# Spectral mixer with two MLPs: whole filters in SBUF, V spread on TensorE, and weights split in pieces in the first batch

## The edit

Filters of batch 0: held whole in SBUF (one tile of 14 items), loaded in two halves; the real part is no longer stored twice, so VectorE multiplies in four operations of 56 or 64 partitions instead of three, in all batches, and a filter load is four transfers instead of six. V: loaded once to 32 partitions, spread to 128 by seven TensorE products with the matrix of copies into two banks, rounded by ScalarE, the rest by VectorE. First MLP's weights: loaded during the frequency stage, split in eight pieces by ScalarE and GpSimd in its last eight items. Second MLP's weights: loaded in turn into the place of two token chunks, and split by VectorE in step 0, 256 columns at a time. Loads from a_scr run two items ahead at the start of an item, where it was three, and a_w has five slots where it had six.

```diff
-            nyquist = (-1.0) ** n2[:, 0]
-            fwd[0, :, 1, 0, 0] = nyquist
-            inv[0, 0, 0, 0], inv[1, 0, 0, 0] = 1, nyquist
+            inv[0, 0, 0, 0] = 1
+            both[0, :R, R] = both[0, R, Q:Q + R] = (-1.0) ** n2[:, 0]
...
-A_IN, A_OUT, A_FILTERS, A_W, A_DIRECT, A_CROSS, A_PARTS = 6, 4, 3, 6, 3, 2, 3
+A_IN, A_OUT, A_W, A_DIRECT, A_CROSS, A_PARTS = 6, 4, 5, 3, 2, 3
+HALVES = ((0, PAIRS // 2), (PAIRS // 2, PAIRS))
...
 def filter_loads(i):
-    return 6 if i else 13
-def filter_count(slots, n, first):
-    return 16 * sum(filter_loads(k % PAIRS) for k in range(first + (n - first) % slots, n + 1, slots))
+    return 4 if i else 7
+def filter_count(n):
+    return 16 * sum(filter_loads(k % PAIRS) for k in range(n % FILTERS, n + 1, FILTERS))
...
+            a_products = pre.sb("direct", [Q, A_DIRECT, 2 * D])
+            a_direct = [a_products[:, s, :] for s in range(A_DIRECT)]
+            u_raw = a_products[:P].rearrange("p s d -> p (s d)")[:, 0:H * RANK]
...
+            raw = pre.slots("raw", [128, D * FF // 128])
+            v_raw = pre.sb("v_raw", [RANK, N])
+            a_f, a_w = pre.sb("f", [Q, PAIRS, 2, D]), pre.slots("w", [Q, 2, W], n=A_W)
...
-        tokens = mem.slots("tokens", [128, NT, D], n=4)
+        chunks = mem.sb("chunks", [128, 4, NT * D])
+        tokens = [chunks[:, s, :].rearrange("p (i d) -> p i d", d=D) for s in range(4)]
+        late_raw = chunks[:, 2:4, :].rearrange("p s d -> p (s d)")
...
-            def load_filter(f, i, done):
+            by_r, by_i = (filt[0:R * H, :].rearrange("(p v) d -> p v d", v=R) for filt in (filt_r, filt_i))
+            def load_filter(f, first, end, done):
                 def one(dst, src):
                     sp.dma_start(dst, src).then_inc(done, 16)
-                by_r, by_i = (filt[0:R * H, :].rearrange("(p v) d -> p v d", v=R) for filt in (filt_r, filt_i))
-                for part, by_p, at in ((0, by_r, 0), (0, by_r, IM), (1, by_i, 0)):
-                    low, high = f[at:at + H, part], f[at + H:at + R, part]
-                    if i:
-                        one(low, by_p[:, 2 * i:2 * i + 2, :])
-                        one(high, by_p[:, R - 2 * i:R - 2 * i - 2:-1, :])
-                        continue
-                    one(high[:, 0:1], by_p[:, H:H + 1, :])
-                    one(high[:, 1:2], by_p[:, R - 1:R, :])
-                    if part == 0 and at == 0:
-                        one(low, by_p[:, 0:2, :])
-                        continue
-                    one(f[at + 1:at + H, part], by_p[1:H, 0:2, :])
-                    one(f[at:at + 1, part, 1, :], by_p[0:1, 1, :])
-                    one(f[at:at + 1, part, 0, :], signs if part else filt_r[N // 2:N // 2 + 1, :])
+                for by_p, at in ((by_r, 0), (by_i, IM)):
+                    low, high = f[at:at + H], f[at + H:at + R]
+                    if first == 0:
+                        one(high[:, 0, 0:1], by_p[:, H:H + 1, :])
+                        one(high[:, 0, 1:2], by_p[:, R - 1:R, :])
+                    one(low.rearrange("p i u d -> p (i u) d"), by_p[:, 2 * first:2 * end, :])
+                    if end > 1:
+                        start = max(first, 1)
+                        one(high[:, start - first:].rearrange("p i u d -> p (i u) d"),
+                            by_p[:, R - 2 * start:R - 2 * end:-1, :])
+                if first == 0:
+                    one(f[R:R + 1, 0, 0, :], filt_r[N // 2:N // 2 + 1, :])
...
+                def load_f(h):
+                    first, end = HALVES[h]
+                    load_filter(a_f[:, first:end], first, end, a_f_loaded[h])
+                def load_raw(m):
+                    matrix, k = ((w1_a, KB), (w2_a, M))[m]
+                    sp.dma_start(raw[m][:].rearrange("p (k n) -> p k n", k=k),
+                                 matrix.rearrange("(k p) n -> p k n", p=128)).then_inc(raw_loaded[m], 16)
...
                 for i in range(PAIRS):
                     if i + A_IN < PAIRS:
                         load_x(i + A_IN)
                     sp.wait_ge(columns_copied, i + 1)
                     sp.dma_start(a_columns[0][i], a_out[i % A_OUT][:]).then_inc(a_out_stored[i % A_OUT], 16)
-                    if i % 3 == 2 and i // 3 < A_FILTERS:
-                        load_w(i // 3)
-                        load_f(i // 3)
-                for k in range(4):
-                    sp.dma_start(v_raw[k * RANK:(k + 1) * RANK, :], V[:, 0:FULL]).then_inc(v_loaded, 16)
+                load_w(0)
+                sp.wait_ge(pads_cleared, 1)
+                load_f(0)
+                sp.dma_start(v_raw[:], V).then_inc(v_loaded, 16)
+                load_w(1)
                 sp.dma_start(gains[:], gain.rearrange("(k p) -> p k", p=128), allow_slow_non_contiguous=True).then_inc(gains_loaded, 16)
-                sp.wait_ge(tail_cleared, 1)
-                for k in range(4):
-                    for low in range(2):
-                        sp.dma_start(v_tail_in[k * RANK:(k + 1) * RANK, low, low * REST:(low + 1) * REST],
-                                     V[:, FULL:N]).then_inc(tail_loaded, 16)
                 all_stored(PAIRS)
-                for i in range(A_FILTERS):
+                for i in range(2):
                     load_a(i)
                 for i in range(PAIRS):
                     n = PAIRS + i
-                    if i + A_FILTERS < PAIRS:
-                        load_w(i + A_FILTERS)
-                        load_a(i + A_FILTERS)
-                        load_f(i + A_FILTERS)
-                    if i == PAIRS - 3:
-                        for m, (matrix, k) in enumerate(((w1_a, KB), (w2_a, M), (w1_b, KB), (w2_b, M))):
-                            sp.dma_start(raw[m][:].rearrange("p (k n) -> p k n", k=k),
-                                         matrix.rearrange("(k p) n -> p k n", p=128)).then_inc(raw_loaded[m], 16)
+                    if i + 2 < PAIRS:
+                        load_w(i + 2)
+                        load_a(i + 2)
+                    if i == 0:
+                        load_f(1)
+                    if i == 4:
+                        sp.wait_ge(tail_cleared, 2)
+                        load_raw(0)
+                    if i == 8:
+                        load_raw(1)
                     sp.wait_ge(c_copied, i + 1)
...
+            def load_late(m):
+                matrix, k = ((w1_b, KB), (w2_b, M))[m]
+                wait(sp, late_split, M * m)
+                sp.dma_start(late_raw.rearrange("p (k n) -> p k n", k=k),
+                             matrix.rearrange("(k p) n -> p k n", p=128)).then_inc(raw_loaded[2 + m], 16)
             first_batch()
-            sp.wait_ge(matrix_split, 4)
             load_tokens(0)
+            sp.wait_ge(matrix_split, 8)
+            load_late(0)
             for g in range(-4, 0):
                 transform(g)
             for t in range(CHUNKS + 1):
                 for p in range(PLACES):
                     transform(PLACES * t + p)
+                    if t == 0 and p == 8:
+                        load_late(1)
...
+                    if c < CHUNKS and p == (7 if first_of_batch else 4 if c == 2 else 1):
                         if first_of_batch:
                             all_out_stored(3 * PAIRS * (c // PER_BATCH))
+                        if c == 2:
+                            sp.wait_ge(late_split, 2 * M)
                         load_tokens(c)
...
-                act.wait_ge(v_loaded, 16 * 4)
-                act.activation(v_all[:], v_raw[:].rearrange("r (k p i) -> r k i p", k=PER_BATCH, i=NT), ACT.Copy).then_inc(v_rounded, 1)
-                act.wait_ge(tail_loaded, 16 * 8)
-                act.activation(v_tail[:], v_tail_in[:], ACT.Copy).then_inc(v_rounded, 1)
+                for k in range(PER_BATCH):
+                    act.wait_ge(v_replicated, k + 1)
+                    act.activation(v_all[:, k], bank[6 + k % 2][:].rearrange("r (p i) -> r i p", i=NT), ACT.Copy).then_inc(v_rounded, 1)
+                act.wait_ge(v_replicated, PER_BATCH + 1)
+                act.wait_ge(tail_cleared, 2)
+                for low in range(2):
+                    act.activation(v_tail[:, low, low * REST:(low + 1) * REST], bank[6][:, 0:REST], ACT.Copy).then_inc(v_rounded, 1)
                 for i in range(PAIRS):
                     n = PAIRS + i
                     act.wait_ge(a_out_stored[n % A_OUT], 16 * (n // A_OUT))
                     act.wait_ge(c_summed, i + 1)
                     act.activation(a_out[n % A_OUT][:], bank[4 + i % 2][:P, :], ACT.Copy).then_inc(c_copied, 1)
+                    if i >= PAIRS - 8:
+                        m, k = divmod(i - PAIRS + 8, 4)
+                        act.wait_ge(raw_loaded[m], 16)
+                        act.activation(piece(m, k, 0), raw[m][:, k * 512:(k + 1) * 512].rearrange("p (m d) -> p m d", d=D),
+                                       ACT.Copy).then_inc(matrix_rounded, 1)
...
-                for s in range(A_FILTERS):
```

(151 more changed lines are left out.)

## The program it belongs to

```python
X = np.fft.rfft(x, axis=1)                       # along the 3136 tokens
y = np.fft.irfft(X * (filt_r + 1j * filt_i)[None], n=3136, axis=1)
h = (y.transpose(0, 2, 1) @ U @ V).transpose(0, 2, 1)
u = y + h
u = u + np.maximum(u @ w_ch1, 0.0) @ w_ch2       # first MLP ("a")
mu, var = u.mean(-1, keepdims=True), u.var(-1, keepdims=True)
xn = (u - mu) / np.sqrt(var + 1e-6) * g_ln
out = u + np.maximum(xn @ w_ch1_b, 0.0) @ w_ch2_b   # second MLP ("b")
```

## The kernel as it stood

| what | before |
|---|---|
| median of three runs | 1500.18 us |
| the profiled execution: time / span | 1499.63 / 1497.8 us |
| granted TensorE clock, mean over the span | 0.961 |
| TensorE / VectorE / ScalarE / GpSimd busy | 93 / 48 / 34 / 25% |
| first inverse product of the frequency stage that the chain of waits shows starts | 58.56 us |
| last copy of the frequency stage ends | 111.4 us |
| first / last product of the rows stage | 124.56 / 166.5 us |
| first product of step 0's MLP | 177.72 us |

### Its profile

One profiled execution on the slowest core, in us unless ns is written; L12 is line 12 of the kernel. 1 busy time (PEld: TensorE's weight loads), 2 busy tenths in 40 slices (PEclk: granted clock), 3 DMA queues, 4 the chain that ended last, 5 costly groups with the idle time before them and its releaser, 6 DMA issues.

```text
span 1497.8 us, 21867 instructions
## 1 busy us (share of the span) xinstructions
PE 1397.6 (93%) x8770; PEld 1231.8 (82%) x8770; DVE 714.1 (48%) x1293; ACT 514.2 (34%) x929; POOL 374.6 (25%) x287
## 2 busy tenths in 40 slices
PE   5464689999999999999999999999999999999998
PEld 1233568998988898999988989989889898998998
DVE  1345425665443445775344456674344444444443
ACT  2212344434334434434334434343342212222222
POOL 1424234554222224542221225442220000000000
PEclk8676689999999999999999999999999999999999
DMA  8596334433323324432323343441320000000000
GB/s 259 143 270 192 109 117 142 135 91 96 115 68 121 109 84 129 139 109 61 103 80 97 115 116 106 124 119 44 121 70 15 29 29 29 29 1 29 22 15 22
DMA packets 93877, 142.43 MB, mean 95 GB/s; under 512 B 13112, under 2 KB 57096, under 8 KB 93648
## 3 DMA queue, kind: packets, MB, share of 16 engines
q1 hardware_dynamic: 93776, 141.03, 31.9%
HBM read 89.60 MB, written 51.38 MB: 94 GB/s over the span
## 4 chain that ended last, share of the span: by engine, by line
PE 90%; DMA 4%; DVE 2%; ACT 1%; issue 1%; SPq 1%; POOL 0%; ACTq 0%; DVEq 0%; POOLq 0%
PE all_bank L105 15%; PE all_bank L106 15%; PE all_bank L107 15%; PE all_bank L1041 12%; PE all_bank L1042 12%; PE all_bank L1043 12%; PE all_bank L1018 3%; DVE pre_part_lo L783 1%; DMA a_scr<-pre_out 1%; DMA pre_in<-a_scr 1%; PE all_bank L954 1%; PE all_bank L953 1%; PE all_bank L1057 1%; PE all_bank L936 1%; PE all_bank L928 1%
## 5 line engine op out<-in xcount | busy, mean ns | idle before, releaser
L1041 PE MATMUL all_bank<-all_w_parts,all_hidden_hi 128*128 128x256 f32 x1568 | 444.6, 284 | 0.0
L1042 PE MATMUL all_bank<-all_w_parts,all_hidden_lo 128*128 128x256 f32 x1568 | 440.5, 281 | 0.0
L1043 PE MATMUL all_bank<-all_w_parts,all_hidden_hi 128*128 128x256 f32 x1568 | 440.2, 281 | 0.0
L636 ACT ACTIVATE all_hidden_hi<-all_bank 128x512 fp32r<-128x512 f32 (+1 forms) x400 | 235.8, 590 | 536.5 <-PE all_bank L107 536.2
L826 DVE SCALAR_TENSOR_TENSOR all_hidden_lo<-all_bank,all_hidden_hi 128x512 fp32r<-128x512 f32 (+1 forms) x400 | 271.7, 681 | 309.8 <-ACT all_hidden_hi L636 308.4
L105 PE MATMUL all_bank<-all_turned_lo,all_w_parts 128*128 128x512 f32 (+1 forms) x800 | 314.0, 393 | 2.5 <-DVE all_turned_lo L820 2.5
L106 PE MATMUL all_bank<-all_turned_hi,all_w_parts 128*128 128x512 f32 (+1 forms) x800 | 313.6, 392 | 0.0
L107 PE MATMUL all_bank<-all_turned_hi,all_w_parts 128*128 128x512 f32 (+1 forms) x800 | 313.3, 392 | 0.0
L1041 PEld LDWEIGHTS all_bank<-all_w_parts,all_hidden_hi 128*128 128x128 f32 x1568 | 295.4, 188 | 1.4 <-issue 0.3
L1042 PEld LDWEIGHTS all_bank<-all_w_parts,all_hidden_lo 128*128 128x128 f32 x1568 | 295.7, 189 | 0.8
L1043 PEld LDWEIGHTS all_bank<-all_w_parts,all_hidden_hi 128*128 128x128 f32 x1568 | 295.6, 189 | 0.0
(11 more groups left out here) (102 smaller groups left out, 1392.1 us busy)
## 6 DMA issues: line engine op xcount, KB each, us to landing
all_tokens<-tokens_scr SPq DMA_DIRECT2D x24, 512.0 KB, 4.3
out_y<-all_tokens SPq DMA_DIRECT2D x24, 512.0 KB, 3.0
all_in<-in_x SPq DMA_DIRECT2D x42, 224.0 KB, 3.1
a_scr<-all_out SPq DMA_DIRECT2D x42, 224.0 KB, 2.2
all_in<-a_scr SPq DMA_DIRECT2D x42, 224.0 KB, 3.6
c_scr<-all_out SPq DMA_DIRECT2D x42, 224.0 KB, 2.7
all_in<-c_scr SPq DMA_DIRECT2D x42, 224.0 KB, 3.3
tokens_scr<-all_out SPq DMA_DIRECT2D x42, 224.0 KB, 2.2
```

Source lines behind the costliest of these rows:

```text
L636: act.activation(hidden_hi[:, m, 0:w], ring[e % 4][:, 0:w], ACT.Relu).then_inc(hi_done, 1)
L1041: pe.matmul(to, hidden_hi[:, m, token], lo, start=m == 0, stop=False)
L1042: pe.matmul(to, hidden_lo[:, m, token], hi, start=False, stop=False)
L1043: done = pe.matmul(to, hidden_hi[:, m, token], hi, start=False, stop=m == M - 1)
```

## On the chip

Change in run time: -0.21%.

The changed kernel takes 1495.94 us (median of 16 runs, 1494.4 to 1499.17), the kernel before 1499.17 us (16 runs, 1497.37 to 1501.04): ratio 0.9979, 95% interval 0.9972 to 0.9987.

A forecast was written before the change was run, and what follows sets the result against it. TensorE was taken to bound the kernel from about 180 us on, with transfers, hand-overs and splits setting the time in the first batch. The terms: -11 + 9 - 4 - 11 + 5 = -12 us, giving 1488 us, range 1472 to 1499.

The forecast's parts named there:

- clear of 0.3%: Whole kernel: faster by over 0.3% at chance 0.78, within 0.3% at 0.16, slower at 0.06.
- The frequency products start 11 us sooner: Before the frequency stage: one copy of V, seven products (estimated 8 us) and a lighter column stage start it 11 us sooner.
- 9 us lost in the frequency stage: Frequency stage: in the last eight items GpSimd's addition stands behind a piece of the weights; 9 us lost.
- the loop at 5 us: Frequency stage, last eight items: one round taken as 0.6 + 1.3 + 1.3 + 1.1 + 0.6 us and waits.
- the forecast's own way to slower: Piece loop takes 6 us an item at the lower clock, step 0 waits 10 us: 1506 us; chance of slower 0.06.
- The last store no longer runs beside 4 MB of weights, 4 us gained: Between frequencies and rows: the last store falls from 7.18 us to about 3 us, 4 us gained.
- 11 us gained in the rows stage: Rows stage: without GpSimd's splits beside VectorE's, items follow after 2.2 us and 42 us become 31.
- 5 us lost in step 0, because VectorE's second half of late splits delays step 1: Step 0: VectorE gets 32 operations, 13 us; the second half delays the rests of step 1's hidden values, 5 us lost.

## Looking back

### Why the prediction was wrong

The forecast was 1488 us (1472 to 1499), faster by 12 us; measured were 1495.94 us, 3.2 us faster (ratio 0.9979). The time lies in the range and the sign is right, but the gain was called clear of 0.3% and is not. The main cause of the small gain: the change freed the rows stage (42.6 to 22.1 us in the traces) and at the same time lengthened the frequency stage by as much (52.8 to 73.7 us), because its loads ran only two items ahead and because GpSimd's addition stood behind a piece of the weights. With both undone the kernel took 1479.59 us in place of 1495.94. The forecast missed the sizes of both stages by about as much, in opposite directions, and it is luck that these misses cancel. What carries the sum away from -12 us is above all the load of V, whose 11 us did not come.

- **"The frequency products start 11 us sooner", since V has one copy to load in place of four.** This step failed: it was 1.1 us. The forecast counted V's copies and not its place in SyncE's order. V was issued after 1.6 MB of filters and landed 12.24 us later; with its load alone put before them it landed after 4.28 us, the first inverse product came 11.1 us sooner, and the kernel took 1486.54 us. The Trainium skill, on its page "DMA: Bandwidth & Descriptors", section "Two DMAs through the same engine are not ordered", says that descriptors of one queue on one engine start in order, though they may end out of it; the landings behind and ahead of the filters (12.24 and 4.28 us) agree. The products that spread V, with their evictions, were sized at 8 us and took 11.1, at a granted clock of 0.50; before the change TensorE had made the first two forward sums while V was being split, and now they stood behind V's products (first forward sum at 51.17 us).
- **"9 us lost in the frequency stage."** The mechanism named, GpSimd's addition behind a piece of the weights, is right, but its size was off: I put the loop at 5 us with 1.1 us for the inverse product, and it took 5.9 us a round from item 8 on, 2.06 us of it for the product at a granted clock of 0.50. That is the 6 us of the forecast's own way to slower. The other half of the loss was passed over. I wrote that loads run one item less ahead and gave it no price, holding the first six items at 3.8 us; they took 31.0 us from item 0 to item 6 in place of 21.2. With three items ahead again this was 22.6 us. Nor did I price where the first MLP's weights now stand, inside the stage: the load from a_scr issued behind their first 1 MB took 9.30 us, 3.22 before it, and the turn of the loop that holds it took 15.1 of the 31.0 us. Whether the weights issued elsewhere would have done as well as the third load ahead is open. What bounded the stage before, SyncE's nine issues an item, was removed as forecast, and what the change left in their place was longer.
- **"The last store no longer runs beside 4 MB of weights, 4 us gained."** It took 2.31 us in place of 7.18, and the whole passage 6.2 us less.
- **"11 us gained in the rows stage."** The mechanism holds (VectorE's splits are long beside GpSimd's of 4.52 us, and short without them), and the gain is nearly twice as large. The forecast counted five long splits; the trace of the kernel before has four, of 4.04 and three times 4.85 us on the chain. Before, VectorE's fourteen splits took 25.1 us in sum and after 9.7 us, 15.4 us less, nearly all of it on the chain. The other 5 us go with the granted clock, 0.67 before and 0.90 after: the 112x512 products took 0.43 us at the lower level (1.2 GHz) and 0.23 to 0.24 at the upper (2.4 GHz). I had held the cadence seen at the lower level, 2.2 us an item, for the whole stage, and it was 1.6. TensorE was busy for 27.3 of 42.6 us before and for 21.3 of 22.1 us after, and was given the upper level from 143 us on. No run separates the clock from the splits.
- **"5 us lost in step 0, because VectorE's second half of late splits delays step 1."** The size is near (6.0 us and 0.7) and the cause wrong, so that the size is luck. With the first matrix's splits merely moved to an earlier place, and all of VectorE's operations kept, the stretch was 47.5 us (47.8 before, 53.8 changed) and the kernel took 1491.22 us. The cost was in SyncE's order: it waited for those splits at place 8, until 205.05 us, with stores behind it, then issued 1 MB ahead of them, and a store behind that took 6.58 us.

In this order the terms missed by +9.9, +11.8, -2.2, -9.5 and +1.7 us: the three in the middle add up to +0.1, and V and step 0 to +11.6. A sum of -12 became -0.4 in the profiled execution, and -3.2 in the medians. With all four waits taken away (three items ahead, the piece after the addition, V first, the late matrix split sooner) the kernel took 1466.21 us, ratio 0.9770: some 30 us more of gain were there to be had, and the order in which the work was issued had hidden them.

### What to carry to other kernels

When a change takes bytes or issues off a stage, price next the loop that remains: from a load's issue over the engines back to the wait that releases the next load, divided by the number of items that one turn spans. Here a turn took 8.6 us in the changed kernel (ScalarE's copies of items 0 and 2, at 59.64 and 68.25 us), which is 4.3 us an item with loads two ahead; three ahead would make it 2.9, an estimate from the same turn, and something else sets the pace. Do this before you accept fewer items ahead. Put side work in a loop at a point of the order where nothing waits for it: after the addition, not before. And an engine that issues transfers in order passes on each of its waits to every transfer behind it, so place a small transfer that is needed soon ahead of a large one that is not.

### What the runs showed of the hardware

VectorE's split, with both operands in SBUF, seems to stand still while GpSimd works on SBUF. The timeline of the kernel before (start us, us, engine, line) has one that lasts as long as GpSimd's operation, which started first, and ends 0.55 us behind it; alone such a split takes 0.69 us:

```profile
145.84 4.52 POOL L701 TENSOR_TENSOR all_w_parts<-pre_raw,all_w_parts 128x2048 fp32r<-128x2048 f32 x1 [5.38 <-DVE all_w_parts L790]
...
146.07 4.84 DVE L783 TENSOR_TENSOR pre_part_lo<-pre_in,pre_part_hi 112x512 fp32r<-112x512 f32 x1 [0.31 <-ACT pre_part_hi L540]
```

In the changed kernel a product with one operand in PSUM runs beside GpSimd undisturbed (0.68 us), while a late split of 128x256 from SBUF takes 1.43 us beside GpSimd and 0.48 us alone:

```profile
91.85 1.26 POOL L722 TENSOR_TENSOR all_w_parts<-pre_raw,all_w_parts 128x512 fp32r<-128x512 f32 x1 [7.32 <-ACT all_w_parts L563]
91.98 0.68 DVE L774 TENSOR_TENSOR pre_direct<-all_bank,pre_f 64x512 f32<-64x512 f32 x1 [0.20 <-PE all_bank L987]
...
188.39 1.30 POOL L741 TENSOR_TENSOR all_part_lo<-all_in,all_part_hi 112x512 fp32r<-112x512 f32 x1 [2.22 <-ACT all_part_hi L633]
...
188.53 1.43 DVE L853 SCALAR_TENSOR_TENSOR all_w_parts<-all_chunks,all_gains,all_w_parts 128x256 fp32r<-128x256 f32 x1
...
190.27 0.48 DVE L853 SCALAR_TENSOR_TENSOR all_w_parts<-all_chunks,all_gains,all_w_parts 128x256 fp32r<-128x256 f32 x1
```

The Trainium skill, page "SBUF — State Buffer", section "SBUF: two separate sides", says the same: VectorE with two SBUF inputs and a GpSimd operation that reads SBUF share a pair of ports that the first of them holds for its whole instruction. The rows above agree: the two splits from SBUF that start behind GpSimd's operation end behind it (4.84 and 1.43 us), and the product with one operand in PSUM does not wait (0.68 us).

I had not expected that a stage could get slower as its transfers got lighter. In the frequency stage the time in which TensorE was not busy grew from 17.9 to 28.0 us, its granted clock fell from 0.79 to 0.59, and the median duration of an instruction of the inverse product rose from 464 to 634 ns, which lengthened the loop further. With loads three ahead and the piece behind the addition the clock there was 0.72, and with all four edits 0.78. How much of the 21 us is the clock by itself was not tried.
